# The remainder of u is added to the channel product's result on GpSimd in place of VectorE

### Which function is being tuned?

```python
# mixer: x (2, 768, 512)
theta = x @ w_theta
y = einsum('ts,bsd->btd', w_tok_r, x*cos(theta)) + einsum('ts,bsd->btd', w_tok_i, x*sin(theta))
u = x + y
x2 = u + maximum(u @ w_ch, 0)          # <- the change acts here
# Fourier mixer and MLP
X = fft(fft(x2, axis=1), axis=2)
u2 = x2 + real(X)
un = (u2 - mean) / sqrt(var + 1e-6)
out = u2 + maximum(un @ w_ch1, 0) @ w_ch2
```

### What does the change do?

The second addition of each tile leaves `ch_tile` and becomes `rest_u` on GpSimd, which does the four of a group ahead of the group's two folds. It waits for the same semaphore as the addition did (`ch_relu`) and raises the same one (`x2_done`).

```diff
@@ gpsimd
+            def rest_u(i):
+
+                b, c, m = i // (2 * ND), i // ND % 2, i % ND
+                cols = slice(c * HALF_S, (c + 1) * HALF_S)
+                pool.wait_ge(ch_relu, i + 1)
+                nc.gpsimd.tensor_tensor(x2[:, b, m, cols], x2[:, b, m, cols], x_lo[b][:, m, cols].bitcast(F32),
+                                        ALU.add).then_inc(x2_done, 1)
+
             for i in range(B * 4):
                 b, c, eo = i // 4, i // 2 % 2, i % 2
                 cols = slice(c * HALF_S, (c + 1) * HALF_S)
+                if eo == 0:
+                    for m in range(ND):
+                        rest_u(i // 2 * ND + m)
                 pool.wait_ge(x2_done, 4 * (i // 2 + 1))
@@ vector, ch_tile
                                                in1=x_hi[b][:, m, cols].bitcast(F32), op0=ALU.max,
                                                op1=ALU.add).then_inc(ch_relu, 1)
-                dve.wait_ge(ch_relu, i + 1)
-                nc.vector.tensor_tensor(y, y, x_lo[b][:, m, cols].bitcast(F32), ALU.add).then_inc(x2_done, 1)
```

### Where does the old version spend its time?

How to read it: one execution, slowest core, us unless ns; L and a number is a source line. 1 busy time by engine, 2 the same in 40 slices (tenths; PEclk the granted TensorE clock), 3 DMA queues, 4 the chain that set the end, 5 groups by cost and what they waited for, 6 DMA issues and landing times.

```text
span 601.4 us, 8950 instructions
## 1 busy us (share of the span) xinstructions
PE 576.9 (96%) x3551; PEld 486.1 (81%) x3551; DVE 298.7 (50%) x618; ACT 201.3 (33%) x457; POOL 195.2 (32%) x193
## 2 busy tenths in 40 slices
PE   7999976999999999989999999999999999999997
PEld 4767764888888888979999788888888888888886
DVE  7999959776474550998689311123201123201112
ACT  6888943533242230433335333311101111101110
POOL 7999975433343330342206454410000000000000
PEclk9999997999999999999999999999999999999999
DMA  8998002212000002311003333200100000100001
GB/s 194 275 223 243 3 1 73 85 52 71 1 1 1 2 1 88 106 35 36 2 1 106 105 106 105 71 1 13 58 0 1 0 1 12 60 0 1 0 1 70
DMA packets 10297, 33.11 MB, mean 55 GB/s; under 512 B 1408, under 2 KB 1792, under 8 KB 10240
## 3 DMA queue, kind: packets, MB, share of 16 engines
q1 hardware_dynamic: 9936, 32.15, 18.9%
q10 hardware_dynamic: 320, 0.39, 0.3%
HBM read 29.39 MB, written 3.15 MB: 54 GB/s over the span
## 4 chain that ended last, share of the span: by engine, by line
PE 77%; DVE 16%; issue 2%; POOL 2%; DMA 1%; ACT 1%; ACTq 0%; DVEq 0%; POOLq 0%
PE banks L980 75%; DVE e_sb L731 3%; DVE x L774 2%; DVE pt_own L759 2%; DVE pt_prev L760 1%; DVE x L770 1%; PE banks L1062 1%; DMA q_in<-qT 1%; DVE bn L884 1%; DVE fold_lo L845 1%; PE banks L1135 1%; DMA stage_mlp<-w 1%; DVE x_lo L838 1%; DVE cs_lo L309 1%; DVE u L892 0%
## 5 line engine op out<-in xcount | busy, mean ns | idle before, releaser
L963 DVE SCALAR_TENSOR_TENSOR h_lo<-banks,h_hi 128x512 fp32r<-128x512 f32 x48 | 33.2, 692 | 199.8 <-ACT h_hi L704 199.8
L704 ACT ACTIVATE h_hi<-banks 128x512 fp32r<-128x512 f32 x48 | 28.7, 598 | 212.0 <-PE banks L980 212.0
L980 PE MATMUL banks<-w_hi,h_hi 128*128 128x512 f32 x192 | 75.7, 394 | 0.0
L980 PE MATMUL banks<-un_hi,w_hi 128*128 128x512 f32 x192 | 75.2, 392 | 0.4 <-DVE un_lo L915 0.4
L980 PE MATMUL banks<-un_lo,w_hi 128*128 128x512 f32 x192 | 75.0, 391 | 0.0
L980 PE MATMUL banks<-w_lo,h_hi 128*128 128x512 f32 x192 | 74.9, 390 | 0.0
L980 PE MATMUL banks<-un_hi,w_lo 128*128 128x512 f32 x192 | 74.8, 390 | 0.0
L980 PE MATMUL banks<-w_hi,h_lo 128*128 128x512 f32 x192 | 74.8, 390 | 0.0
L303 POOL TENSOR_TENSOR w_lo<-stage_mlp,w_hi 128x512 fp32r<-128x512 f32 x32 | 41.1, 1309 | 61.2 <-ACT w_hi L289 61.2
L980 PE MATMUL banks<-tok_hi,z_hi 128*128 128x512 f32 x192 | 50.4, 344 | 0.0
L980 PE MATMUL banks<-tok_lo,z_hi 128*128 128x512 f32 x192 | 49.9, 341 | 0.0
(11 more groups left out here) (134 smaller groups left out, 1191.0 us busy)
## 6 DMA issues: line engine op xcount, KB each, us to landing
stage_mlp<-w SPq DMA_DIRECT2D x16, 512.0 KB, 3.5
v_sb<-v SPq DMA_DIRECT2D x8, 576.0 KB, 21.6
stage<-w_tok SPq DMA_DIRECT2D x6, 768.0 KB, 4.4
out<-u SPq DMA_DIRECT2D x12, 256.0 KB, 2.1
k_in<-kT SPq DMA_DIRECT2D x14, 198.0 KB, 14.5
q_in<-qT SPq DMA_DIRECT2D x14, 192.0 KB, 15.9
stage<-dft_s SPq DMA_DIRECT2D x3, 768.0 KB, 4.3
stage<-w_theta SPq DMA_DIRECT2D x2, 512.0 KB, 11.7
```

What stands on the lines that cost most here:

```text
L704: nc.scalar.activation(h_hi[:, g % 3], bank[UP_BANK[g % 3]][:], ACT.Relu).then_inc(hhi_done, 1)
L963: nc.vector.scalar_tensor_tensor(out=h_lo[:, g % 3], in0=bank[UP_BANK[g % 3]][:], scalar=0.0, in1=h_hi[:, g % 3].bitcast(F32), op0=ALU.max ...
L980: return pe.matmul(o, lhsT, rhs, start=start, stop=stop, skip_group_check=True)
```

### What were the times without the change?

| | |
|---|---|
| median of 3 runs | 603.92 us (603.78 to 604.45) |
| the profiled execution, its own time | 603.15 us |
| its span in the profile | 601.4 us |
| busy, share of the span | TensorE 96%, VectorE 50%, ScalarE 33%, GpSimd 32% |
| mean granted clock of TensorE | 0.99 |

### Did it help?

The edit cost 0.51% of the run time.

| | before | after |
|---|---|---|
| median of 8 runs | 604.27 us (602.86 to 605.16) | 607.25 us (604.97 to 608.41) |
| ratio | | 1.0051, interval 1.0038 to 1.0064 |
| the profiled execution, its own time | 603.15 us | 608.41 us |
| its span | 601.4 us | 606.7 us |
| VectorE / GpSimd busy | 298.7 / 195.2 us | 290.6 / 214.3 us |

The account below looks back on a forecast made before the run. VectorE was taken to set the pace where the change acts, with GpSimd's added work outweighing its relief: +1.6 us at the feature transform and about +1 us behind it gave 606.4 us, range 603.0 to 609.2 us.

Parts of the forecast that it names:

- GpSimd becomes the limit up to the transform: Ahead of the first feature transform: a group costs GpSimd 7.9 us, over 11 us with collisions, against TensorE's 8.4 us.
- The addition costs 1.05 us on GpSimd: Each moved addition on GpSimd: about 1.05 us, estimated from 1.83 us for 768 columns and 1.31 us for 512.
- The two engines exclude each other where both work on two operands in SBUF: VectorE and GpSimd, both operands in SBUF: `cs_lo` and two `fold_lo` add 3.4 us per group to GpSimd.
- At most 2.7 us of VectorE's relief can reach the end: Up to the first transform: TensorE then limits, after its 2.16 us wait and 0.5 us of smaller stalls.
- The relief of "some 8 us": VectorE's work up to the wait for the last `fold_lo`: some 8 us less, from 12 of the 16 additions.
- The fourth `fold_lo` ends 1.6 us later, and so does the first transform start: Ahead of the first feature transform: `fold_lo` ends near 269.1 us instead of 267.5, +1.6 us at the transform.
- The charge for GpSimd: Per group: 7.9 us for four additions and two folds, plus 3.4 us for collisions, over 11 us.
- Tile 14 waits 1 to 1.5 us more: Behind the first transform's start: later `fold_lo` hold VectorE's half-spectra, so channel tile 14 waits; about +1 us in the sum.

### Why was the prediction right in sum, and not in its terms?

The main cause: with the additions in GpSimd's queue ahead of the folds, the third group's first fold is ready only at 275.8 us, VectorE waits for its rounding in the middle of its program, and channel tile 14 on TensorE waits 2.67 us for VectorE. With all additions left on GpSimd and only the rounding and subtraction of that group's folds placed behind this point, the kernel took 604.34 us, 1.0012 of the kernel before (interval 1.0002 to 1.0021); the change as it is has 1.0051 (1.0038 to 1.0064), or 607.25 us against 604.27. In the traces the products of the last channel group took 12.78 us in the changed kernel, 9.49 us with that order and 8.33 us before; the order's gain is smaller than this because the first transform then has the stretch at half the clock again (10.20 us in place of 8.72).

- *GpSimd becomes the limit up to the transform.* Right. After the change its additions and folds follow each other without a break from 252.88 to 277.6 us. A group of four additions and two folds takes 10.5 us there (6.89 + 3.62), where TensorE needs 8.4 us for its four tiles.
- *The addition costs 1.05 us on GpSimd.* Right: 1.00 us alone. On VectorE it took 0.56 us, or 1.61 us beside a fold.
- *The two engines exclude each other where both work on two operands in SBUF.* Right, a bit dear: 3.4 us a group were charged, 2.9 us are seen (6.9 us against 4 x 1.00). With two of VectorE's `cs_lo` taken away, which frees VectorE too, a group of additions fell from 6.87 to 5.35 us and the kernel to 603.37 us. The Trainium skill, "SBUF — State Buffer", section "Who interferes with whom", says that a VectorE instruction with two inputs in SBUF contends with a GpSimd instruction that reads SBUF, and that the order of issue decides which of them blocks. The trace agrees: the GpSimd addition that began at 250.34 us beside a `cs_lo` that ran from 250.17 to 251.92 us took 2.46 us and ended 0.88 us after it, while VectorE's first operation of a tile, which reads PSUM and one operand in SBUF, stays at 0.55 us throughout.
- *At most 2.7 us of VectorE's relief can reach the end.* Too small. With the addition on neither engine the transform started 3.5 us earlier and the kernel took 600.35 us, 0.9950 of the kernel before. The 2.7 us are three idle times of the profile, and each is counted from the modelled end of the product before it; the products start every 0.17 us and are shown 0.33 us long. From start to start the same three gaps cost 3.5 us: the channel products ahead of the transform took 28.48 us before and 24.96 us without the addition. The relief of "some 8 us" that was capped so was itself low: the twelve additions take 10.9 us (eight of 0.56, four of 1.61 or 1.62), but nothing in the sum rests on that.
- *The fourth `fold_lo` ends 1.6 us later, and so does the first transform start.* This term was wrong: the transform starts 28.32 us after the rounding of u begins, before it was 28.28. Relief and new work cancel at this point. The charge for GpSimd was 7.9 + 3.4 = 11.3 us a group, and the trace has 10.5; over the two groups ahead of the transform that is 1.6 us, the size of the error. How the 1.6 us were worked out from the charge isn't said, so that this is the whole reason is not shown.
- *Tile 14 waits 1 to 1.5 us more.* The mechanism was named rightly and its size was off: 2.67 us, and behind it ten products at half the clock, 0.32 us apart in place of 0.17. No term stood for the clock. In the profiled execution the first transform, in turn, was spared the half clock that it had before (-1.47 us, against some 1.6 us behind the wait), so that 3.0 us remain.

The forecast sum, 1.6 + 1.0 us (with the 603.92 us before it gives 606.5 us, not 606.4), and the measured 3.0 us are close by luck: the first term was 1.6 us too high, and the second, which carries the whole loss, about 2 us too low. That GpSimd's queue would make tile 14 wait was foreseen; that nothing would be lost at the transform was not.

### What carries over to other kernels?

Taking work off the engine that sets the pace gained nothing here, because it went to the head of the queue that the same engine waits for. Before such a move, add up the receiving engine's queue to the next thing that it owes, with the price there (1.00 us in place of 0.56) and with the collisions (6.9 us for four in place of 4.0). Then follow the late result into every in-order program that holds a wait for it: here the expensive wait stood in VectorE's program behind the first transform's start, to which the forecast gave the smaller term, and moving two kinds of operation in the order took the ratio from 1.0051 to 1.0012.

### What did the runs show of the hardware?

- Price of a two-input fp32 operation on GpSimd, without collisions: 0.60 us for 192 columns, 1.00 for 384, 1.31 for 512 (mean of 32), 1.83 for 768 (half of 3.65 for two); VectorE took 0.56 us for 384. The Trainium skill, "GPSIMD Engine Reference", section "Engine selection", gives about twice VectorE's time for two-input operations; the trace has 1.8 times.
- A longer wait need not cost the clock. Before, TensorE waited 2.16 us, resumed at 267.62 us at 2.4 GHz and fell to half of it, 1.2 GHz, from 269.0 to 272.3 us (granted clock 0.51). After the change it waited 3.16 us at the same place and ran the whole transform at 2.4 GHz (1.00); then it waited 2.67 us ahead of tile 14 and came back at 1.2 GHz at once (0.50). With the third group's folds rounded and subtracted later it waited 3.21 us ahead of the transform and did fall, from 269.1 to 272.4 us. So the length of the last wait alone doesn't decide it.
- The times of the changed kernel spread over 3.4 us, and they go with the mean granted clock of the execution: three at 0.991 took 604.97 to 606.45 us, five at 0.986 to 0.989 took 606.96 to 608.41 us. In which stage the seven executions without a trace lost their clock is not on record.
